# Query turns before the scalings, the last list scatter behind the stored rows, and the second expert's first matrix in the last group

**Profile.** One profiled execution on the slowest core, in us unless ns is written; L12 is line 12 of the kernel. 1 busy time (PEld: TensorE's weight loads), 2 busy tenths in 40 slices (PEclk: granted clock), 3 DMA queues, 4 the chain that ended last, 5 costly groups with the idle time before them and its releaser, 6 DMA issues. The chain is left out here.

```text
span 1379.2 us, 21188 instructions
## 1 busy us (share of the span) xinstructions
PE 1342.3 (97%) x6823; PEld 1100.6 (80%) x6823; DVE 838.6 (61%) x1797; ACT 550.6 (40%) x1097; POOL 500.0 (36%) x589
## 2 busy tenths in 40 slices
PE   5999999999999999999999999998999999999997
PEld 5887888888888888878887887876788888888886
DVE  3476574574574674674675756555666666666665
ACT  3443334233333233333333333333455545445543
POOL 2642232232132232232132225404555555555551
PEclk9999999999999999999999999998999999999999
DMA  8644656666666567557565564878995113851270
GB/s 231 185 109 152 201 118 198 191 134 195 190 139 206 162 145 215 159 142 214 154 155 154 150 147 155 223 238 226 326 335 211 48 49 115 301 209 48 71 265 21
DMA packets 224809, 237.50 MB, mean 172 GB/s; under 512 B 100142, under 2 KB 143054, under 8 KB 224722
## 3 DMA queue, kind: packets, MB, share of 16 engines
q1 hardware_dynamic: 173042, 210.67, 51.2%
q0 software_dynamic: 9472, 19.96, 4.4%
q10 hardware_dynamic: 42208, 5.79, 2.6%
HBM read 148.07 MB, written 89.30 MB: 172 GB/s over the span
## 5 line engine op out<-in xcount | busy, mean ns | idle before, releaser
L690 POOL TENSOR_TENSOR stage<-stage,stage_hi 128x512 f32<-128x512 f32 x128 | 171.3, 1338 | 540.1 <-ACT stage_hi L1159 538.7
L1509 DVE TENSOR_TENSOR g_sb<-g_sb 128x512 f32<-128x512 f32 x144 | 102.4, 711 | 294.7 <-ACT g_hi L1216 291.7
L1214 ACT ACTIVATE g_sb<-ps_h 128x512 f32<-128x512 f32 x144 | 86.1, 598 | 455.3 <-DVE g_lo L1513 229.1
L835 PE MATMUL ps_h<-xT_hi,weights 128*128 128x512 f32 (+1 forms) x580 | 230.3, 397 | 0.0
L835 PE MATMUL ps_y<-g_hi,weights 128*128 128x512 f32 x576 | 228.1, 396 | 0.0
L837 PE MATMUL ps_h<-xT_hi,weights 128*128 128x512 f32 (+1 forms) x580 | 225.5, 389 | 0.0
L836 PE MATMUL ps_h<-xT_lo,weights 128*128 128x512 f32 (+1 forms) x580 | 225.2, 388 | 0.0
L837 PE MATMUL ps_y<-g_hi,weights 128*128 128x512 f32 x576 | 224.5, 390 | 0.0
L836 PE MATMUL ps_y<-g_lo,weights 128*128 128x512 f32 x576 | 224.3, 389 | 0.0
L1244 ACT ACTIVATE kv_sb<-ps_h 32x256 f32<-32x256 f32 x384 | 143.8, 374 | 121.4 <-PE ps_h L1011 110.7
L1011 PE MATMUL ps_y<-weights,xT_hi 128*128 128x512 f32 x656 | 176.8, 391 | 0.7 <-DVE xT_lo L1690 0.7
(11 more groups left out here) (265 smaller groups left out, 1726.3 us busy)
## 6 DMA issues: line engine op xcount, KB each, us to landing
stage<-in_moe_w SPq DMA_DIRECT2D x128, 256.0 KB
w_hi<-stage_hi SPq DMA_DIRECT2D x128, 256.0 KB
w_lo<-stage SPq DMA_DIRECT2D x128, 256.0 KB
weights<-w_hi SPq DMA_DIRECT2D x32, 1024.0 KB, 5.5
weights<-w_lo SPq DMA_DIRECT2D x32, 1024.0 KB
rows<-y_sb SPq DMA_DIRECT2D x36, 256.0 KB
k_sb<-in_k SPq DMA_DIRECT2D x28, 160.0 KB, 3.4
v_sb<-in_v SPq DMA_DIRECT2D x28, 160.0 KB, 3.3
```

Of the source, the lines that this page charges most:

```text
L690: pool.tensor_tensor(stage[n % 2][:, :], stage[n % 2][:, :], stage_hi[n % 2][:, :].bitcast(F32), ALU.subtract).then_inc(split_lo, 1)
L835: pe.matmul(out_ap, lhs[0], rhs[0], start=start, stop=False)
L1214: act.activation(g_sb[:, :], ps_h[c % 2][:, 0:GROUP], ACT.Relu).then_inc(h_read, 1)
L1509: dve.tensor_tensor(g_sb[:, :], g_sb[:, :], g_sb[:, :], ALU.mult).then_inc(g_done, 1)
```

**Timings so far.**

| | before |
|---|---|
| median of 3 executions | 1378.05 us |
| profiled execution: its time / its span | 1380.95 us / 1379.2 us |
| TensorE matmul busy | 1342.3 us, 97% |
| VectorE busy | 838.6 us, 61% |
| ScalarE busy | 550.6 us, 40% |
| GpSimd busy | 500.0 us, 36% |
| mean granted TensorE clock | 0.993 of full speed |
| DMA, mean over the span | 172 GB/s |

**Task.**

```python
def _attn_ref(q, k, v, g_norm):            # 8 batches, 8 heads, 576 rows, 64 columns
    kv = np.einsum('bhsd,bhse->bhde', k, v)
    out = np.einsum('bhsd,bhde->bhse', q, kv)
    rms = np.sqrt(np.mean(out * out, axis=-1, keepdims=True) + 1e-06)
    return out / rms * g_norm

def _moe_ref(x, w_in, w_out):              # x 4608 x 512, w_in 512 x 2048, w_out 2048 x 512
    r = np.maximum(x @ w_in, 0.0)
    return (r * r) @ w_out

def _moe2_ref(x, modality_id, w_gate, modality_bias, w1, w2):   # 8 experts, w1[e] 512 x 1024, w2[e] 1024 x 512
    logits = x @ w_gate + modality_bias[modality_id]
    e_idx = np.argmax(logits, axis=1)
    probs = softmax(logits)                # the gate of a row is the probability of its expert
    gate_w = probs[np.arange(N), e_idx]
    for e in range(E):
        mask = e_idx == e
        h = np.maximum(x[mask] @ w1[e], 0.0)
        out[mask] = gate_w[mask, None] * (h @ w2[e])
    return out

# reference: x = attention, its heads side by side as 4608 rows of 512; x = _moe_ref(x); out = _moe2_ref(x)
```

**Modification.** The turns of the query blocks 1, 2 and 3 stand one place sooner in ATTEND. For blocks 1 and 2 this puts them in front of a scaling in the same chunk of VectorE's work; block 3 stays alone in its chunk. SyncE loads the four pieces of the second expert's first matrix (4 MB) between those of expert 0, in the last group, and so starts the latter sooner; they no longer stand around the store of the last group's rows. GpSimd scatters the last group's numbers after all rows are stored, and not before. VectorE prepares the numbers of the last group's rows at the end of that group, not in the routing behind it, and leaves out three steps of the last routing.

```diff
--- before.py
+++ after.py
@@ -87,9 +87,9 @@
              (15, "scale", 0), (16, "scale", 1), (19, "scale", 2), (20, "scale", 3)]
     ATTEND = [(5, "kv", 0), (5, "kv", 1), (10, "kv", 2), (10, "kv", 3),
               (8, "qT", 0), (14, "heads", 0), (17, "xT", 0),
-              (16, "qT", 1), (18, "heads", 1), (21, "xT", 1),
-              (20, "qT", 2), (22, "heads", 2), (25, "xT", 2),
-              (24, "qT", 3), (26, "heads", 3), (29, "xT", 3)]
+              (15, "qT", 1), (18, "heads", 1), (21, "xT", 1),
+              (19, "qT", 2), (22, "heads", 2), (25, "xT", 2),
+              (23, "qT", 3), (26, "heads", 3), (29, "xT", 3)]
     PREPARE = [(0, "early", 0), (22, "rows", 0), (24, "rows", 1), (26, "rows", 2), (30, "last bias", 0)]
 
     split_dram = {
@@ -342,7 +342,7 @@
         early_row_in = [sem(f"early_row_in{T}") for T in range(EARLY)]
         strips_ps, strips_done, gate_spread, y_turns, wg_in, route_made = (
             sem(x) for x in ("strips_ps", "strips_done", "gate_spread", "y_turns", "wg_in", "route_made"))
-        spread_ps, tables_made = sem("spread_ps"), sem("tables_made")
+        spread_ps, tables_made, sent_made = sem("spread_ps"), sem("tables_made"), sem("sent_made")
 
 
         passed = sem("passed")
@@ -578,14 +578,15 @@
                             sp.dma_start(kept_ids[:, columns], lists_dram[first_slot:first_slot + blocks * P, :].rearrange(
                                 "(t p) o -> p (t o)", p=P), allow_slow_non_contiguous=True).then_inc(kept_in, 16)
                     if m.c == GROUPS - 1:
-                        for piece in FIRST_WEIGHTS_AT.get(c, ()):
-                            sp.wait_ge(h_ps, m.count(CH, 2 * piece + 2))
-                            load_weights(0, 0, piece)
+                        for e, piece in FIRST_WEIGHTS_AT.get(c, ()):
+                            sp.wait_ge(h_ps, m.count(CH, 2 * piece + (2 if e == 0 else 5)))
+                            load_weights(e, e, piece)
                 if m.c == GROUPS - 1:
                     for n in range(2):
                         sp.wait_ge(stage_out[n], PIECES // 2 * 32)
 
-            FIRST_WEIGHTS_AT = {8: (0,), 9: (1,), 10: (2,), 11: (3,), 12: (4,), 13: (5,), 15: (6, 7)}
+            FIRST_WEIGHTS_AT = {5: [(0, 0)], 6: [(0, 1)], 7: [(0, 2)], 8: [(0, 3)], 9: [(1, 0)], 10: [(0, 4)], 11: [(1, 1)],
+                                12: [(0, 5), (1, 2)], 13: [(1, 3)], 14: [(0, 6)], 15: [(0, 7)]}
             KV_AT, ROWS_AT = (0, 0, 3, 3), 11
             sp.wait_ge(xT_ps, TILES)
             for hp in range(2):
@@ -595,34 +596,30 @@
                 load_own_piece(n)
             all_groups(group)
 
-            def load_w1(e, pieces=range(4)):
-
-                if e > 1:
-                    sp.wait_ge(h_ps, tile_before(sp, e - 1) * 2 + (GROUPS * CH + 2))
-                    sp.sem_inc(passed, 1)
-                for piece in pieces:
+            def load_w1(e):
+
+                sp.wait_ge(h_ps, tile_before(sp, e - 1) * 2 + (GROUPS * CH + 2))
+                sp.sem_inc(passed, 1)
+                for piece in range(4):
                     at_once = 2
                     if piece >= at_once:
                         sp.wait_ge(weights_in[e % 2][piece - at_once], filled(e))
-                    elif e > 1:
+                    else:
                         sp.wait_ge(weights_in[(e - 1) % 2][piece + 6], filled(e - 1))
                     load_weights(e, e % 2, piece)
 
             def load_w2(e):
 
-                if e > 1:
-                    sp.wait_ge(y_ps, tile_before(sp, e - 1) + (GROUPS + 1))
-                    sp.sem_inc(passed, 1)
+                sp.wait_ge(y_ps, tile_before(sp, e - 1) + (GROUPS + 1))
+                sp.sem_inc(passed, 1)
                 for piece in range(4, 8):
                     sp.wait_ge(weights_in[e % 2][piece - 2], filled(e))
                     load_weights(e, e % 2, piece)
 
             sp.wait_ge(y_ps, GROUPS)
-            load_w1(1, range(2))
             for T in range(EARLY):
                 sp.wait_ge(early_row_in[T], 64)
             store_rows(Group(GROUPS - 1))
-            load_w1(1, range(2, 4))
 
 
             sp.wait_ge(scattered, GROUPS * TILES * 16)
@@ -631,7 +628,9 @@
                          ).then_inc(lists_in, 16)
 
             sp.wait_ge(lists_in, 16)
-            load_w2(1)
+            for piece in range(4, 8):
+                sp.wait_ge(weights_in[1][piece - 2], filled(1))
+                load_weights(1, 1, piece)
             sp.wait_ge(tiles_done, 1)
             for e in range(2, E):
                 load_w1(e)
@@ -796,10 +795,10 @@
 
             all_groups(group)
 
+            pool.wait_ge(rows_out, 64 * GROUPS)
             send_ids(Group(GROUPS - 1))
 
             def first_ids():
-                pool.wait_ge(rows_out, 64 * GROUPS)
                 pool.wait_ge(next_set, 1)
                 for at, blocks in ((0, slice(0, 2)), (LIST // P, slice(2, 3))):
                     n_blocks = blocks.stop - blocks.start
@@ -1068,7 +1067,7 @@
                     prefix(last_group)
                 elif place == "hidden":
                     pe.wait_ge(entries_done, GROUPS)
-                    pe.matmul(ps_b[0:1, 0:E], ones[:, 0:1], before[:, 0, :], start=True, stop=True).then_inc(counts_ps, 1)
+                    pe.matmul(ps_b[0:1, 0:E], ones[:, 0:1], before[:, TILES, :], start=True, stop=True).then_inc(counts_ps, 1)
                     pe.wait_ge(slots_done, TILES + 1)
                     for b in range(SLOT_BLOCKS):
                         for t in range(TILES):
@@ -1372,6 +1371,10 @@
                     x_lo(n)
                 elif what == "last bias":
                     routing("bias", Group(GROUPS - 1))
+                    dve.wait_ge(ids_sent, GROUPS)
+                    dve.tensor_copy(sent[:, :], token[:, :]).then_inc(sent_made, 1)
+                    dve.wait_ge(sent_made, 1)
+                    dve.tensor_scalar(sent_past, sent[:, :], -4.0 * N, None, ALU.add).then_inc(slots_done, 1)
 
             def turn_x(T, before_last=None):
 
@@ -1475,6 +1478,9 @@
                     then(dve.tensor_tensor(lg[:, 4, :, :], lg[:, 0, :, :], onehot[:, :, :], ALU.mult))
                     then(dve.tensor_reduce(pick[:, 6, :], lg[:, 4, :, :], AX_X, ALU.add))
                     dve.wait_ge(ids_sent, r.count(1, 1))
+                    if r.c == GROUPS - 1:
+                        dve.tensor_copy(entry_i[:, :], pick[:, 6, :]).then_inc(entries_done, 1)
+                        return
                     then(dve.tensor_copy(entry_i[:, :], pick[:, 6, :]))
                     then(dve.tensor_copy(sent[:, :], token[:, :]))
                     then(dve.tensor_copy(before[:, 0, :], before[:, TILES, :]))
@@ -1560,7 +1566,6 @@
                 dve.wait_ge(stage_out[1], E * D * F // (P * PIECE) * 32)
                 for t in range(TILES):
                     dve.tensor_scalar(slot_of[t], slots, pick[:, 6, t:t + 1], None, ALU.is_equal).then_inc(slots_done, 1)
-                dve.tensor_scalar(sent_past, sent[:, :], -4.0 * N, None, ALU.add).then_inc(slots_done, 1)
 
             def block_ids():
 
@@ -1604,7 +1609,7 @@
                     nonlocal step
                     step += 1
                     instruction.then_inc(route_step, 1)
-                    dve.wait_ge(route_step, GROUPS * ROUTE_STEPS + step)
+                    dve.wait_ge(route_step, GROUPS * ROUTE_STEPS - 3 + step)
 
                 dve.wait_ge(counts_ps, 1)
                 then(dve.tensor_scalar(tiles_i[0:1, 2, :], ps_b[0:1, 0:E], float(P - 1), None, ALU.add))
```

**Outcome.** Run time went down by 0.66%.

The changed kernel takes 1370.08 us (median of 5, 1368.66 to 1372.26) against 1378.05 us: 0.9934 of before, 95% interval 0.9914 to 0.9953. In a second session, beside other kernels, the same program took 1371.17 us against 1378.52 us, a ratio of 0.9952 (0.9939 to 0.9964).

A forecast was written before the change was run, and what follows sets the result against it. TensorE, busy 97% of the span, was taken to bound the kernel, so only its gaps counted: 3.5 + 0.7 + 2.5 + 0.5 = 7.2 us, from 1378.05 to 1371 us, 8 times in 10 between 1366.5 and 1376.

The forecast's parts named there:

- 3.5 us for the turns: In the groups: query turns done 1.8 us sooner cover each TensorE wait of at most 0.6 us; 3.5 us off.
- 0.7 us for the routing: Last group's routing: four small VectorE operations leave the path to the slot comparison, where TensorE waited 1.4 us; 0.7 us off.
- 2.5 and 0.5 us at the handover: Handover to the experts: rows go alone, fetch begins 2 to 3 us sooner; 2.5 us off, plus 0.5 us for slow matmuls.
- TensorE's stop for the fetched tile: Handover to the experts: TensorE waits 4.7 us for the first tile fetched by the list; an earlier fetch takes 2.5 us off.
- 0.5 us for slow matmuls: Behind the gap at the handover to the experts: 0.5 us off for slow matmuls.
- The danger named: Handover: later scatter delays the list's read from 945.32 to 950, TensorE and VectorE stop, giving 1380 us; chance of slower 0.06.

**Why the prediction was right.**

The forecast was 1371 us, and the kernel takes 1370.08 us, 8.0 us less than before. The sum was 3.5 us for the turns, 0.7 us for the routing, and 2.5 and 0.5 us at the handover. Its first term was right in size. The other three, 3.7 us together, measured 2.5 us together (0.4 to 4.6). Two of the reasons given were wrong, one term was too small and one cannot be found in the time, so the closeness of the total is partly luck.

**The turns were to give 3.5 us, by TensorE no longer waiting for turned query blocks.** With the turns alone the kernel took 0.9971 of before, 4.0 us less, and all stops for a turned tile went away. This is the larger part of the outcome. But the prediction had let each turn pay for its own wait. TensorE stopped for block 2 only, and yet the turn of block 1 alone took 4.1 us off and ended those stops. In block 1's chunk a scaling by the gates had run into a subtraction of GpSimd and took 1.80 us in place of 0.64 us. The query turn takes 0.70 us beside the same subtraction, so with the turn first VectorE's chunk is 0.6 us shorter (2.93 us in place of 3.53 us). VectorE's last product in a chunk releases ScalarE's next one, and by this link the lateness had come to block 2's turn. Each undisturbed group is 0.6 to 0.8 us shorter. That the turn's time counts in itself is shown by the opposite edit: with both turns behind both scalings TensorE's stops rose from 3.5 to 9.5 us and the kernel took 1.0065 of before. The two turns are two ways to remove one lateness, so they do not add up: all three gave 0.9971, the first alone 0.9970. The third turn moved places but not its order in the chunk.

**The handover was to give 2.5 us, because the rows' store would no longer share the queues with weights.** The rest of the change, without the turns, took 0.9982 of before. In the traces the start of the fetch came 2.9 us sooner after the store (11.6 us in place of 14.5 us), so the size was near; the reason was not. It is the scatter of 4-byte entries that held up the signal of the stored rows. With the weights put back around the store, and the scatter behind the rows, GpSimd was released 6.9 us after the first store, and the kernel took 0.9948 of before, as with the weights early (0.9952). With the weights early and the scatter back in front, it was released after 13.8 us and the kernel took 0.9965. Over all traces the release came after 13.6 to 15.2 us where the scatter ran beside the store (6 traces), and after 6.8 to 6.9 us where it ran behind it (8 traces). The 4.9 us of GpSimd's own time for the scatter, which now stands in the way of the fetch, takes back most of these 7 us; that part was reckoned rightly. It was luck that the edit also moved the scatter, which the prediction had counted as a cost only: with the weights moved but the scatter in front, the release hardly came sooner (13.8 us in place of 14.5 us).

What the scatter's move is worth in time is less sure. Moved alone, it gave 0.9989 of before (0.9974 to 1.0003). From the last copy of the ninth group to the end of the span, the six traces with the scatter beside the store took 461.4 to 464.9 us, and the eight with it behind 457.8 to 461.1 us, on average 3.3 us less.

**TensorE's stop for the fetched tile, 4.7 us before, was taken for the steady price of the handover, with 0.5 us for slow matmuls behind it.** It is not steady: of the six traces with the scatter beside the store, three have it (4.7, 4.7 and 3.8 us), and three have other and shorter stops, though the release came as late in them. Of the four with the handover code of before, only that of before has it. The 0.5 us was too small where the stop is there. In the trace of before the clock was 0.50 of full speed for 3 us behind the stop, and twelve products took 4.74 us in place of 2.72 us, 2.0 us more. In the other two traces with such a stop, twelve took 4.2 and 5.1 us.

**The shorter last routing was to give 0.7 us.** TensorE's wait there fell from 1.4 to 0.5 us, but with the old routing put back the kernel took 0.9950 of before, and with the new one 0.9952. An effect of this size is below what these runs resolve.

**The danger named was that the list, scattered 5 us later, would be read 5 us later.** In the changed kernel its read left 18.8 us after the first store, against 17.7 us before. The other traces show why so little was lost. With the scatter beside the store and the weights early, the read left after 14.3 and 14.4 us, so the scatter's move does cost some 4 us there. With the weights around the store, as before, it left after 17.7 to 20.9 us: the scatter beside the store needed 11.3 to 14.0 us from the end of its last issue to the read, in place of 8.1 and 8.2 us with the weights early. Behind the store it needs 6.6 to 7.5 us, with the weights at either place, and the read leaves after 18.3 to 19.5 us. TensorE stopped 1.2 us for the list. With that stop taken away by a later turn of the lists, the kernel took 0.9949 of before: nothing more to be had there.

The main cause of the measured outcome, then, is VectorE's chunk with the first query turn, which no longer lets a scaling run into GpSimd's subtraction: that alone took 4.1 us off. All else together gave some 2.5 us. The only part of it with a clear effect in the traces is the last rows' signal, no longer held up by the scatter; its own share of the time is not shown beyond the noise. The moved weights have no part in it that can be measured. What stays open: how the signal of landed rows is held up, and whether the weights and the routing give the last 1 to 2 us between the two of them (with turns and scatter alone the kernel took 0.9967, 0.9952 to 0.9981).

**What to carry to other kernels.**

A wait names who was late, not where the lateness began: follow it back through the chunk in front, and look for an instruction that takes much longer than its like (1.80 against 0.64 us). Between two orders of independent VectorE work, put first what is not slowed by the GpSimd instruction that runs at that time. And look twice at a scatter of single words that runs beside a store whose landing something waits for. Behind the store it costs its own issue time (4.9 us here), and the store's signal comes some 7 us sooner. And before the longest stop of a trace goes into a sum, see in a second trace of the same code whether it is there too: the one of 4.7 us stood in one of four traces of the same handover code.

**What the runs showed of the hardware.**

A VectorE product of two SBUF operands that starts beside a GpSimd subtraction takes as long as that one lasts, and nearly its own time on top (0.64 us alone): GpSimd's ran from 280.69 to 281.98 us, and the scaling ended at 282.54 us, 0.56 us later. A transpose of the same size, from one operand, took 0.70 us beside the same subtraction. The Trainium skill, in "SBUF — State Buffer", section "SBUF: two separate sides", says that a VectorE instruction with two SBUF inputs and a GpSimd instruction that reads SBUF take a shared pair of ports in turn, for the whole of one instruction. By that rule, the traces agree.

Four stores of 256 KB each signalled late when four scatters of 4-byte entries were issued in the same microseconds: 13.6 us after the first store, with no data moved in the last 6.7 us. Without the scatter beside them it was 6.8 us, 0.2 to 0.7 us behind the last data. The Trainium skill, in "DMA: Bandwidth & Descriptors", section "Anatomy of one DMA — SWDGE (gpsimd) path", puts most of a fixed 2 us on the receipt of the last write, for transfers that GpSimd issues. These stores are SyncE's, and the wait behind their last data was under 1 us alone and several times 2 us beside the scatter, so the measurement decides.

TensorE's granted clock was 0.50 of full speed, its level of 1.2 GHz, from 957 to 960 us in the trace of before, behind a stop of 4.7 us. With the turns alone it was 1.00 in that stretch, where TensorE had worked without a stop.

Groups of about 99 us were now and then 1 to 4 us longer, in any of the kernels. In the longest, 103.4 us, ScalarE had waited up to 5.0 us for a weight piece from DRAM, and the transfers ran at 62 GB/s over 15 us. Such groups are part of the noise in which a gain of 1 us cannot be told.
